# A linear-attention and mixture-of-experts kernel: TensorE's attention written as a loop over batches, six input buffers, and another order of the weight loads

### Which function is being tuned?

```python
# q, k, v: (4, 8, 768, 64) float32
gamma = 1.0 - 2.0 ** (-5.0 - np.arange(H))
for t in range(S):
    state = gamma[None, :, None, None] * state + np.einsum('bhd,bhe->bhde', k[:, :, t], v[:, :, t])
    y[:, :, t] = scale * np.einsum('bhd,bhde->bhe', q[:, :, t], state)
# x: (3072, 512) rows of y;  E = 8 experts, F = 1024
logits = x @ w_gate;  e_idx = argmax(logits);  gate_w = softmax(logits)[e_idx]
out[mask] = gate_w[mask, None] * eom[mask, e, None] * (np.maximum(x[mask] @ w1[e], 0.0) @ w2[e])
# soft mixture over the same rows: phi (512, 32), 8 experts with 4 slots each
logits = x @ phi
slot_input = softmax(logits, axis=0).T @ x
slot_out[e] = np.maximum(slot_input[e] @ w1[e], 0.0) @ w2[e]
return softmax(logits, axis=1) @ slot_out
```

### What was edited?

TensorE's attention becomes a hardware loop of four passes, one for each batch, with six tiles in the body. The indices of buffers are then constants of the body, and semaphore values become expressions of the loop's register. To make all passes alike, the first tile does a turn of a zeroed tile, some counters start higher, and there are six input buffers instead of five (the turned tiles move to another area for it). A count on a semaphore of its own follows the waits of each step. The first expert's w1 leaves the input stream and is loaded behind the last q, k, v, and its splitting moves from attention to the routing stage. In each expert chunk the order of loads becomes w1 pieces with halves of v1 between them, and w2 last; the turned w2 of experts 6 and 7 move into the first chunk. The matmuls' operands are otherwise as they were.

```diff
-NB, NX = 5, 8
+NB, NX = CH, 8
...
-        xT = [put(f"xT{i}", [PAIRS, P], at=a) for i in range(2)]
...
+        xT = [put(f"xT{i}", [PAIRS, P], at=r) for i in range(2)]
...
-        W1_TILES = (5, 9, 13, 17)
...
             for i in range(NB, T):
                 load_in(i)
-                if i in W1_TILES:
-                    load_w1(0, W1_TILES.index(i))
-            for e_ in range(2):
-                load_wT(e_)
+            load_wT(0)
+            load_w1(0, 0)
+            load_wT(1)
+            for p in range(1, NP):
+                load_w1(0, p)
             sp.wait_ge(s_av, T)
             for e_ in range(2, ROUTED):
                 load_wT(e_)
             for s in range(NS):
                 sp.wait_ge(s_xg[s], 16)
-            for e_ in range(ROUTED, NE):
-                if e_ >= 6:
-                    sp.wait_ge(s_wr, e_ - 4)
-                load_wT(e_)
+            load_wT(ROUTED)
...
+            def load_v_part(n, part):
+                at = slice(part * UNIT // 2, (part + 1) * UNIT // 2)
+                sp.dma_start(V_AT[n][:, at], v1_h[n][:, at]).then_inc(s_v[n], 16)
 
             for i in range(MAIN):
                 nxt = i + 1 < MAIN
                 if nxt:
                     sp.wait_ge(s_H, FT * i + 2)
                     load_w1(i + 1, 0)
+                if i == 0:
+                    sp.wait_ge(s_wr, 2)
+                    load_wT(6)
+                if 1 <= i <= 5:
+                    if i == 1:
+                        sp.wait_ge(s_wr, NE)
+                    load_v_part(i - 1, 0)
+                if nxt:
                     sp.wait_ge(s_H, FT * i + 4)
                     load_w1(i + 1, 1)
                 if i == 0:
-                    sp.wait_ge(s_wr, 1)
-                    load_w2(0)
-                elif nxt:
-                    sp.wait_ge(s_aw, i)
-                    load_w2(i)
+                    sp.wait_ge(s_wr, 3)
+                    load_wT(7)
+                if 1 <= i <= 5:
+                    load_v_part(i - 1, 1)
                 if nxt:
                     sp.wait_ge(s_H, FT * i + 6)
                     load_w1(i + 1, 2)
-                if 1 <= i <= 5:
-                    if i == 1:
-                        sp.wait_ge(s_wr, NE)
-                    load_v(i - 1)
-                if nxt:
                     sp.wait_ge(s_H, FT * i + 8)
                     load_w1(i + 1, 3)
+                    if i == 0:
+                        sp.wait_ge(s_wr, 1)
+                    else:
+                        sp.wait_ge(s_aw, i)
+                    load_w2(i)
...
+            pool.memset(xT[1][:, :, :], 0.0)
...
+            pool.sem_inc(s_kd, 1)
...
-                act.wait_ge(s_xt, i + 1)
+                act.wait_ge(s_xt, i + 2)
...
+            act.sem_inc(s_lg, 2)
...
-                if i in W1_TILES:
-                    w1_high(0, W1_TILES.index(i))
...
             for e_ in range(1, ROUTED):
+                w1_high(0, e_ - 1)
                 w2_parts_keep(e_)
                 w2_phi_keep(e_)
+            w1_high(0, NP - 1)
...
-                if i + 1 < T:
-                    dve.wait_ge(s_kvd, i + 2)
+                dve.wait_ge(s_kvd, i + 2)
...
-                    dve.wait_ge(s_lg, ROUND * (r_ + 1))
+                    dve.wait_ge(s_lg, ROUND * (r_ + 1) + 2)
...
+            dve.sem_inc(s_y, 1)
...
-                if i - 3 in W1_TILES:
-                    w1_low(0, W1_TILES.index(i - 3))
...
+            w1_low(0, 0)
             for s in range(NS):
                 x_low(0, s)
+            for p in range(1, NP):
+                w1_low(0, p)
...
-            def scores(i):
-                pe.wait_ge(s_in[i % NB], 16 * (i // NB + 1))
+            def scores(i, c, bt):
+                pe.wait_ge(s_in[c], 16 * (bt + 1))
                 pe.wait_ge(s_Sb, i + 1)
-                if i + 1 < T and (i + 1) % CH > 0:
-                    pe.wait_ge(s_Sa, (i + 1) // CH * (CH - 1) + (i + 1) % CH)
+                if c + 1 < CH:
+                    pe.wait_ge(s_Sa, bt * (CH - 1) + c + 1)
+                pe.sem_inc(s_alone_pe, 1)
                 for a_ in range(PAIRS):
                     for n, x in ((0, 0), (1, 1), (0, 1), (1, 0)):
                         h_, x_ = slice(n * HD, (n + 1) * HD), slice(x * HALF, (x + 1) * HALF)
                         at = a_ * HALF
-                        mm = pe.matmul(sbank[x_, n, at:at + HALF], qk[i % NB][h_, 1, a_, x_], qk[i % NB][h_, 0, a_, x_], start=True, stop=True)
+                        mm = pe.matmul(sbank[x_, n, at:at + HALF], qk[c][h_, 1, a_, x_], qk[c][h_, 0, a_, x_], start=True, stop=True)
...
-            def q_times_state(i):
-                if i > 0:
-                    pe.wait_ge(s_y, i)
-                for x in range(1 if i % CH == 0 else 0, 2):
-                    st = (st_a[i % 3], st_b[i % 2])[x]
+            def q_times_state(i, c):
+                pe.wait_ge(s_y, i + 1)
+                pe.sem_inc(s_alone_pe, 1)
+                for x in range(1 if c == 0 else 0, 2):
+                    st = (st_a[c % 3], st_b[c % 2])[x]
...
+            def kv_product(i, c):
+
                 pe.wait_ge(s_kd, i + 1)
+                if not isinstance(i, int):
+                    pe.sem_inc(s_alone_pe, 1)
...
-            def x_gates(i):
-                if i == 0:
-                    pe.wait_ge(s_gw, 16)
-                pe.wait_ge(s_y, i + 1)
-                if i > 0:
-                    pe.wait_ge(s_lg, i)
+            def x_gates(i, c):
+
+                pe.wait_ge(s_y, i + 2)
+                pe.wait_ge(s_lg, i + 2)
+                pe.sem_inc(s_alone_pe, 1)
                 for a_ in range(KT):
-                    mm = pe.matmul(xbank[:, a_ // 2, a_ % 2 * GW:(a_ % 2 + 1) * GW], xT[i % 2][:, a_, :], gw144[:, a_, :], start=True, stop=True)
+                    mm = pe.matmul(xbank[:, a_ // 2, a_ % 2 * GW:(a_ % 2 + 1) * GW], xT[c % 2][:, a_, :], gw144[:, a_, :], start=True, stop=True)
                 mm.then_inc(s_xt, 1)
...
-            def scores_times_v(i):
+            def scores_times_v(i, c):
                 pe.wait_ge(s_m, i + 1)
                 pe.wait_ge(s_qs, i + 1)
+                pe.sem_inc(s_alone_pe, 1)
...
-            kv_product(0)
-            for i in range(T):
-                scores(i)
-                if i + 1 < T:
-                    kv_product(i + 1)
-                q_times_state(i)
-                if i > 0:
-                    x_gates(i - 1)
-                scores_times_v(i)
-            x_gates(T - 1)
+            kv_product(0, 0)
+            pe.wait_ge(s_gw, 16)
+            pe.wait_ge(s_z, 1)
+            with pe.Fori(0, BATCH) as bt:
+                for c in range(CH):
+                    i = bt * CH + c
+                    scores(i, c, bt)
+                    kv_product(i + 1, (c + 1) % CH)
+                    q_times_state(i, c)
+                    x_gates(i - 1, (c - 1) % CH)
+                    scores_times_v(i, c)
+            x_gates(T - 1, CH - 1)
...
-            pe.wait_ge(s_lg, T)
+            pe.wait_ge(s_lg, T + 2)
...
-                    pe.wait_ge(s_v[n], 16 * NP if n in (5, 7) else 16)
+                    pe.wait_ge(s_v[n], 16 * NP if n in (5, 7) else 16 if n == 6 else 32)
```

More of the change, by code:

```diff
@@ L491, in _ @@
                 sp.wait_ge(s_xg[s], 16)
-            for e_ in range(ROUTED, NE):
-                if e_ >= 6:
-                    sp.wait_ge(s_wr, e_ - 4)
-                load_wT(e_)
+            load_wT(ROUTED)
+            load_wT(ROUTED + 1)
+            def load_v_part(n, part):
+                at = slice(part * UNIT // 2, (part + 1) * UNIT // 2)
+                sp.dma_start(V_AT[n][:, at], v1_h[n][:, at]).then_inc(s_v[n], 16)
             for i in range(MAIN):
@@ L1277, in q_times_state @@
                             h_ = slice(n * HD, (n + 1) * HD)
-                            mm = pe.matmul(y_at(a_, n, x), st[h_, a_, :], qk[i % NB][h_, 0, a_, x * HALF:(x + 1) * HALF],
+                            mm = pe.matmul(y_at(a_, n, x), st[h_, a_, :], qk[c][h_, 0, a_, x * HALF:(x + 1) * HALF],
                                            start=(a_ < 2), stop=False, skip_group_check=True)
                 mm.then_inc(s_qs, 1)
-            def kv_product(i):
+            def kv_product(i, c):
                 pe.wait_ge(s_kd, i + 1)
+                if not isinstance(i, int):
+                    pe.sem_inc(s_alone_pe, 1)
                 for a_ in range(PAIRS):
@@ L1288, in kv_product @@
                         at = KV_AT.start + a_ * HD
-                        mm = pe.matmul(sbank[n * HD:(n + 1) * HD, x, at:at + HD], kdec[i % 2][x_, e_], kv[i % NB][x_, 1, e_], start=True, stop=True)
+                        mm = pe.matmul(sbank[n * HD:(n + 1) * HD, x, at:at + HD], kdec[c % 2][x_, e_], kv[c][x_, 1, e_], start=True, stop=True)
                 mm.then_inc(s_kvd, 1)
-            def x_gates(i):
-                if i == 0:
-                    pe.wait_ge(s_gw, 16)
-                pe.wait_ge(s_y, i + 1)
-                if i > 0:
```

(26 more changed lines are left out.)

### What does the profiler show before the change?

One profiled execution on the slowest core, in us unless ns is written; L12 is line 12 of the kernel. 1 busy time (PEld: TensorE's weight loads), 2 busy tenths in 40 slices (PEclk: granted clock), 3 DMA queues, 4 the chain that ended last, 5 costly groups with the idle time before them and its releaser, 6 DMA issues.

```text
span 546.4 us, 12993 instructions
## 1 busy us (share of the span) xinstructions
PE 450.8 (83%) x5695; PEld 350.5 (64%) x5695; DVE 222.2 (41%) x465; ACT 171.5 (31%) x344; POOL 107.4 (20%) x119
## 2 busy tenths in 40 slices
PE   2876597677487999999899798898997999679992
PEld 1765476666263787887787588676775797322561
DVE  1446567664360102343343253433533543325242
ACT  0013133222522334444333342443334432201041
POOL 2413233320012202212213022022130020210000
PEclk9999989878867799999899899999999999859996
DMA  8967869884746993215809519359085173989988
GB/s 322 355 208 250 276 230 321 269 330 180 307 156 217 384 362 98 80 61 181 343 15 312 213 45 367 120 169 362 5 300 229 28 303 140 384 336 379 422 297 295
DMA packets 29867, 131.81 MB, mean 241 GB/s; under 512 B 4144, under 2 KB 11056, under 8 KB 22000
## 3 DMA queue, kind: packets, MB, share of 16 engines
q1 hardware_dynamic: 22176, 116.72, 58.0%
q0 software_dynamic: 4176, 7.93, 5.1%
q10 hardware_dynamic: 3456, 6.29, 3.0%
HBM read 117.63 MB, written 13.29 MB: 240 GB/s over the span
## 4 chain that ended last, share of the span: by engine, by line
PE 59%; DMA 18%; issue 9%; DVE 5%; ACT 4%; SPq 2%; POOL 1%; ACTq 0%; POOLq 0%; DVEq 0%
DMA w_raw<-in_w 15%; PE sbank L1368 6%; PE sbank L1370 6%; PE sbank L1369 6%; PE xbank L1299 5%; PE ybank L1430 3%; PE xbank L1473 3%; PE xbank L1339 3%; PE ybank L1455 3%; PE xbank L1333 3%; PE sbank L1594 3%; PE ybank L1278 2%; PE ybank L1383 2%; PE ybank L1310 2%; DMA out<-orow 2%
## 5 line engine op out<-in xcount | busy, mean ns | idle before, releaser
L1368 PE MATMUL sbank<-xT_hi,w_hi 128*128 128x432 f32 x256 | 99.4, 388 | 12.4 <-ACT hT L710 11.0
L1370 PE MATMUL sbank<-xT_hi,w_lo 128*128 128x432 f32 x256 | 93.3, 365 | 0.0
L1369 PE MATMUL sbank<-xT_lo,w_hi 128*128 128x432 f32 x256 | 93.1, 364 | 0.0
L854 DVE TENSOR_TENSOR w_lo<-w_raw,w_hi 128x1024 fp32r<-128x1024 f32 x32 | 39.2, 1225 | 107.1 <-ACT w_hi L657 107.1
L1368 PEld LDWEIGHTS sbank<-xT_hi,w_hi 128*128 128x128 f32 x256 | 49.5, 194 | 25.7 <-ACT hT L710 13.2
L597 POOL DMA_INDIRECT xg<-x_rows,token_of_row x32 | 32.6, 1020 | 145.8 <-PE ybank L1383 131.4
L710 ACT ACTIVATE hT<-sbank 128x432 f32<-128x432 f32 x64 | 33.4, 527 | 80.0 <-PE sbank L1370 80.0
L604 POOL DMA_INDIRECT slot_logits<-lcur,logit_row_of_row x32 | 33.2, 1037 | 108.2 <-DVE lcur L1037 100.9
L1370 PEld LDWEIGHTS sbank<-xT_hi,w_lo 128*128 128x128 f32 x256 | 49.3, 193 | 2.4
L1369 PEld LDWEIGHTS sbank<-xT_lo,w_hi 128*128 128x128 f32 x256 | 49.7, 194 | 1.7
L657 ACT ACTIVATE w_hi<-w_raw 128x1024 fp32r<-128x1024 f32 x32 | 33.7, 1054 | 44.0 <-DMA w_raw<-in_w 44.0
(11 more groups left out here) (162 smaller groups left out, 646.8 us busy)
## 6 DMA issues: line engine op xcount, KB each, us to landing
qkv<-in_qkv SPq DMA_DIRECT2D x23, 1024.0 KB, 6.3
w_raw<-in_w SPq DMA_DIRECT2D x32, 512.0 KB, 9.9
units<-in_w2t SPq DMA_DIRECT2D x8, 2048.0 KB, 13.9
w<-in_w SPq DMA_DIRECT2D x8, 2048.0 KB, 10.5
units<-in_v SPq DMA_DIRECT2D x14, 1024.0 KB, 12.4
units<-in_v SPq DMA_DIRECT2D x5, 2048.0 KB, 16.1
x_rows<-xraw ACTq DMA_DIRECT2D x24, 256.0 KB, 7.8
out<-orow SPq DMA_DIRECT2D x12, 512.0 KB, 5.8
```

The costliest lines, as they stand in the source:

```text
L854: dve.tensor_tensor(piece_of(w1_lo, p), piece_of(w1_raw, p), piece_of(w1_hi, p).bitcast(F32), ALU.subtract).then_inc(s_lo1, 1)
L1368: pe.matmul(out, wh, xh, start=first_, stop=False)
L1369: pe.matmul(out, wh, xl, start=False, stop=False)
L1370: return pe.matmul(out, wl, xh, start=False, stop=last_)
```

### How fast was the old version?

| what | value |
|---|---|
| median of 3 runs | 551.26 us (549.53 to 551.39) |
| the profiled execution's own time | 548.18 us |
| its span | 546.4 us |
| mean granted TensorE clock | 0.928 |
| TensorE busy | 450.8 us (83%) |
| VectorE busy | 222.2 us (41%) |
| ScalarE busy | 171.5 us (31%) |
| GpSimd busy | 107.4 us (20%) |
| DMA | 131.81 MB, mean 241 GB/s |

### What was expected?

Two stretches were taken to matter: TensorE's gaps in attention from late code, and late w1 pieces in expert chunks. 551.3 - 14 - 3 - 8 + 1 = 527.3, called 529 us, range 513 to 554.

### Did it help?

The edit saved 8.9% of the run time.

| | before | after |
|---|---|---|
| median | 551.33 us (549.53 to 554.11, 4 runs) | 502.48 us (500.89 to 504.26, 4 runs) |
| span of the profiled execution | 546.4 us | 502.3 us |
| packets of the instruction queue | 47 | 29 |

The ratio is 0.9111, with a 95% interval of 0.9059 to 0.9163: 48.9 us less, where about 22 us were forecast. Runs of a kernel that lie over 1.5% above its fastest one are left out where times are compared.

The account below looks back on a forecast made before the run.

Parts of the forecast that it names:

- 14 us for the loop: TensorE's attention: looped code kept in its buffer spares three of four passes fetching, up to 21.6 us; 14 booked.
- 8 us for the order of loads: Expert chunks: w1 piece 2 issued at the sixth hidden tile lands in time; 8 booked of 11.0 us waits for hT.
- Code that comes late: Attention: 28.8 us of issue waits are late blocks of code, queued behind the 1 MB input loads.
- The share that returns as other waits: Attention: some of the 21.6 us returns as waits for VectorE, inputs and values computed in registers, so 14 booked.
- Sixth buffer and w1 out of the input stream, 3 us: Attention: these two should remove about half of the 7.1 us wait for k_decayed, 3 us.
- The moved w1 conversions, 1 us: Before the first expert chunk: the moved conversions of w1 cost about 1 us.
- The pieces land in time: Expert chunks: w1 piece 2, issued at the sixth hidden tile instead of after times_w2, lands in time.
- The way to slower: Attention: jumps drop buffered code, register arithmetic adds over 1 us a tile; 15 us lost, 559 us total; slower 0.18.

### Why was the prediction wrong?

It had the direction and both main mechanisms and missed the size by half: 551.33 to 502.48 us, where 529 had been forecast with a lower bound of 513. The steps that failed are its two large terms, both too small: 14 us for the loop, where passes 2 to 4 of attention shrank by 24.4 us, and 8 us for the order of loads, where the middle chunks shrank by 22.0 us.

**Main cause.** Two savings of like size. TensorE's attention code is fetched once instead of four times: with straight code and everything else of the change kept the kernel took 527.1 us, so the loop is worth 24.6 us. The w1 pieces no longer stop ScalarE and VectorE in the expert chunks: with the loop and buffers kept and the old order of loads put back it took 526.94 us, so the order is worth 24.5 us. Together that is 49.1 us, where 48.9 us were measured; each of the two is uncertain by a few microseconds.

**Code that comes late: right.** The prediction read 28.8 us of issue waits in attention as late blocks of code and asked whether six tiles of code, some 110 KB, stay in TensorE's buffer. They do: in passes 2 to 4 the instruction queue moved 18 packets of about 16 KB before the change and none after it (47 and 29 over the span), and the issue waits there fell from 20.6 to 0.6 us. With twelve tiles in the body there were 50 packets, 5.65 us of standstill at the jump, and 542.4 us. The Trainium skill, "Runtime: NRT & Kernel Launch", section "Instruction fetch mechanics", states 128 KiB of instruction memory for TensorE, filled in 16 KiB blocks. The traces agree: a body of 98 to 110 KB was kept and one twice as large was not. The same section says that a taken branch to a target outside the current two blocks forces a fetch before execution goes on; here each of the three jumps back over about six blocks left a gap of 0.3 us and no packet was moved, so the measurement decides against it for this engine.

**The share that returns as other waits, and the busy time: the mis-sized term.** The prediction took 21.6 us as the most that three passes could give, and booked 14, because registers, inputs and VectorE would take some back. In passes 2 to 4 the issue waits shrank by 20.0 us, and 4.6 us came back as waits for xT (from 4.0 to 8.6 us). That is less than was allowed for. And a second gain was not booked at all: with nearly the same instructions TensorE was busy for 59.7 us there instead of 68.5. 20.0 less 4.6 and 8.8 more make 24.2 of the 24.4 us. Over all of attention the four kinds of 64x64 matmul were busy for 84.0 us before (20.2 + 20.1 + 19.6 + 24.1) and 75.0 us after (17.6 + 18.8 + 17.3 + 21.3). The granted clock in passes 2 to 4 was 0.91 before and 1.00, the upper level of 2.4 GHz, after. Before the change it stood at 0.50, the lower level of 1.2 GHz, at 70 to 72 us, behind a gap that ended at 67.6 us and was 3.36 us long, at 110 to 112 us behind one of 2.48 us, and from 122 to 126 us behind one of 3.43 us that ended at 120.9 us. That the gaps brought the clock down is read from this order of events; no run parts the two.

**Sixth buffer and w1 out of the input stream, 3 us: wrong.** The single wait of 7.1 us for k_decayed was taken for a late load in mid-attention. It is the first matmul of the kernel, waiting for the first load; it ends at 7.14 us in the trace before and is 7.0 us long after. The kernel with straight attention had the buffers and the moved w1 and ended attention at 143.15 us, against 141.31. What they are worth beside the loop was not tried: with it the DMA engines were busy 96% of passes 2 to 4, against 75% before, so 2 MB of w1 more in that stretch could cost there.

**Expert chunks, 8 us: right mechanism, mis-sized.** The prediction counted 11.0 us of waits for hT. It passed over 6.3 us in the same list, the product p times h waiting for pT, which has the same cause, VectorE held by the split of the next piece:

```profile
PE ybank L1455 <- DVE pT L1055: 6.3, 6, 1.7
```

Together they are 17.3 us; the idle time of TensorE in the five middle chunks was 17.0 us before and 0 after. Another 5 us were busy time: TensorE's busy sum in those chunks fell from 164.7 to 159.8 us, at a granted clock of 0.95 in two of them before and 1.00 after. The middle chunks gave 22.0 us, and 2.3 us were lost again in the first two; why was not taken apart. The landing time was misread as well: the 16.84 us in the chain belong to piece 3, issued at 254.30 us behind w2 and v1. Piece 2 was issued at 253.35 us and its split began at 264.83.

**The moved w1 conversions, 1 us: not seen.** The stretch between attention and the first chunk, where they went, took 39.0 us instead of 39.6.

**The pieces land in time: true, and not the point.** Lateness alone cost almost nothing. With the old order of loads, and pieces 11.2 us in landing at the median, but with the splits of pieces 2 and 3 put later in the order of ScalarE and VectorE, the kernel took 503.85 us. What stopped TensorE was that both engines work in order and waited for a load ahead of work that TensorE needed sooner.

**The way to slower: its conditions did not hold.** It wanted the buffered code dropped at each jump and over 1 us of register arithmetic a tile. The first is what the body of twelve tiles did: there attention ended 16 us after that of straight code. The second is not seen: in passes 2 to 4 TensorE was idle for 9.3 us in all, 8.6 of them waiting for xT, with up to nine waits for values computed in registers in each of 18 tiles.

**Open.** Why the blocks come late is settled in part. With straight code and v alone loaded from the seventh tile on, the gaps in ten tiles fell from 11.9 to 6.1 us, and one gap of 5.09 us stood where the 2 MB weight loads began. What sets the remainder was not tried.

### What carries over to other kernels?

When an engine that issues many short instructions shows gaps for which the profile names no cause, compare the packets of the instruction queue with the size of the code. Here a loop whose body TensorE could keep removed them, and one with twice the body made it worse. When TensorE waits for an engine that is mostly idle, look what that engine was waiting for just before. A wait for a load that is placed ahead of urgent work cost 24.5 us here, and the late load as such hardly anything; moving the load and moving the work both cured it. Add up all waits of one cause, those behind another engine too, before sizing a gain.

### What did the runs show of the hardware?

- TensorE kept a loop body of six blocks (about 98 KB by packets) over four passes: no instruction packet was moved in passes 2 to 4. It kept nothing of a body twice that size: 29 against 50 packets over the span.
- A jump back within the kept body left a gap of about 0.3 us; at the jump back to code that had to be fetched TensorE stood still for 5.65 us.
- Waits against values computed in registers, up to nine a tile, left no visible cost: 3.83 us a tile, of which 0.5 us were idle and nearly all of that was waiting for VectorE's xT.
- With the gaps of up to 3.4 us gone, TensorE's busy time for passes 2 to 4 of attention fell as well, from 68.5 to 59.7 us, while the granted clock rose from 0.91 to 1.00.
